# The last stage of two chained FFNs: 512 moving columns for all seven products of an output block

### Which function is being tuned?

```python
def _moe2_ref(x, w_in, w_out):
    h = x @ w_in
    beta = 1.0
    neg = h <= -beta
    pos = h >= beta
    g = np.where(pos, h, np.where(neg, 0.0, (h + beta) ** 2 / (4.0 * beta)))
    return (g @ w_out).astype(np.float32)
```

### What was edited?

In blocks 1 to 7 all seven products have the form of product 1: a matmul of 512 moving columns (high part x both weight parts, which land in the two halves of a bank) and one of 256. Each product has a bank of its own; the banks are a ring of eight, of which a block takes the next seven. The halves of each bank are added by VectorE in `empty_whole`, with two operations where there was one. Blocks 0 and 8 keep four banks. The emptying of a block moves up by one batch (two for block 0) in VectorE's program.

```diff
--- before.py
+++ after.py
@@ -75,7 +75,8 @@
 D_BANKS = (6, 7, 0)
 
 A_STEPS = (4, 6, 8, 9, 11, 13, 15)
-Y_BANKS = ((1, 6, 7, 0), (2, 3, 4, 5))
+Y_BANKS = (1, 6, 7, 0)
+RING = (2, 3, 4, 5, 1, 6, 7, 0)
 LATE = GROUPS - FPAIRS
 BATCHES = TWINS * SUB * FPAIRS // 2
 G_TAIL = 6
@@ -161,6 +162,17 @@
         wl_all = w_lo[:, :, :].rearrange("p j n -> p (j n)")
         A_COLS = OPS * HALF
         A_END = FPAIRS * A_COLS
+
+        tokens = TWINS * SUB
+
+        def whole(t):
+
+            return 0 < t < tokens - 1
+
+        def y_banks(t):
+
+            n = OPS if whole(t) else 4
+            return Y_BANKS if t == 0 else tuple(RING[(OPS * (t - 1) + k) % 8] for k in range(n))
 
         def a_slot(p, cols=A_COLS):
             return wh_all[:, A_COLS * p:A_COLS * p + cols], wl_all[:, A_COLS * p:A_COLS * p + cols]
@@ -307,6 +319,7 @@
         part_done = sem("part_done")
         s1_made = sem("s1_made")
         s1_added = sem("s1_added")
+        e_half = sem("e_half")
         e_made = sem("e_made")
         out_done = [sem(f"out_done{i}") for i in range(2)]
         out_end = sem("out_end")
@@ -768,29 +781,32 @@
 
             def out_banks(b):
                 t = b // (FPAIRS // 2)
-                return (ps[:, k, :].rearrange("p (h n) -> p h n", h=2) for k in Y_BANKS[t % 2])
-
-            def w_hi_part(at):
-                return wh_all[:, at:at + HALF]
+                return (ps[:, k, :].rearrange("p (h n) -> p h n", h=2) for k in y_banks(t))
+
+            def out_pair(b, i, k, bank):
+
+                t, q = divmod(b, FPAIRS // 2)
+                for j in range(2):
+                    if t == 0:
+                        pe.wait_ge(wo_split, 2 * q + j + 1)
+                    gh, gl = g_op(b, i, j)
+                    at = A_COLS * (2 * q + j) + HALF * k
+                    first, last = q == 0 and j == 0, q == FPAIRS // 2 - 1 and j == 1
+                    pe.matmul(bank, gh, w_both[:, :, at:at + HALF], start=first, stop=False, skip_group_check=True)
+                    mm = pe.matmul(bank[:, 0, :], gl, wh_all[:, at:at + HALF], start=False, stop=last,
+                                   skip_group_check=True)
+                return mm
 
             def out_1(b):
 
                 t, q = divmod(b, FPAIRS // 2)
-                y1, y26, y57, y34 = out_banks(b)
+                y1, *_ = out_banks(b)
                 pe.wait_ge(g2_split, b + 1)
                 if q == 0 and t == 1:
                     pe.wait_ge(gate_p, GROUPS - 1)
                 if q == 0 and t >= 2:
-                    pe.wait_ge(s1_added, t - 1)
-                for j in range(2):
-                    if t == 0:
-                        pe.wait_ge(wo_split, 2 * q + j + 1)
-                    gh, gl = g_op(b, A11, j)
-                    at = A_COLS * (2 * q + j) + HALF * B11
-                    first, last = q == 0 and j == 0, q == FPAIRS // 2 - 1 and j == 1
-                    pe.matmul(y1, gh, w_both[:, :, at:at + HALF], start=first, stop=False, skip_group_check=True)
-                    mm = pe.matmul(y1[:, 0, :], gl, w_hi_part(at), start=False, stop=last, skip_group_check=True)
-                mm.then_inc(part_done, 1)
+                    pe.wait_ge(e_made, 4 * (t - 1))
+                out_pair(b, A11, B11, y1).then_inc(part_done, 1)
 
             def out_2(b):
 
@@ -798,8 +814,8 @@
                 y1, y26, y57, y34 = out_banks(b)
                 if q == 0 and t == 0:
                     pe.wait_ge(c12_made, GROUPS - 2)
-                if q == 0 and t >= 2:
-                    pe.wait_ge(e_made, 4 * (t - 2) + 1)
+                if q == 0 and t > 0:
+                    pe.wait_ge(s1_added, t)
                 out_part(b, A12, B21, y26[:, 0, :], True)
 
             def out_6(b):
@@ -813,18 +829,40 @@
                 y1, y26, y57, y34 = out_banks(b)
                 if q == 0 and t == 0:
                     pe.wait_ge(c12_made, GROUPS - 1)
-                if q == 0 and t == 1:
-                    pe.wait_ge(gate_p, GROUPS)
-                if q == 0 and t >= 2:
-                    pe.wait_ge(e_made, 4 * (t - 2) + 3)
+                if q == 0 and t > 0:
+                    pe.wait_ge(e_made, 4 * (t - 1) + 1)
                 out_part(b, S1, T1, y57[:, 0, :], True)
                 out_part(b, S3, T3, y57[:, 1, :], False).then_inc(part_done, 1)
                 if q == 0 and t == 0:
                     pe.wait_ge(c12_made, GROUPS)
-                if q == 0 and t >= 2:
-                    pe.wait_ge(e_made, 4 * (t - 2) + 4)
                 out_part(b, S4, B22, y34[:, 0, :], True)
                 out_part(b, A22, T4, y34[:, 1, :], False).then_inc(part_done, 1)
+
+            def out_whole(b):
+
+                t, q = divmod(b, FPAIRS // 2)
+                y1, y2, y6, y5, y7, y3, y4 = out_banks(b)
+                out_1(b)
+                if q == 0 and t > 1:
+                    pe.wait_ge(s1_added, t)
+                out_pair(b, A12, B21, y2)
+                if q == 0 and t == 1:
+                    pe.wait_ge(gate_p, GROUPS)
+                elif q == 0:
+                    pe.wait_ge(e_made, 4 * (t - 1) + 1)
+                out_pair(b, S2, T2, y6).then_inc(part_done, 1)
+                out_pair(b, S1, T1, y5)
+                if q == 0 and t == 1:
+                    pe.wait_ge(s1_added, 1)
+                elif q == 0:
+                    pe.wait_ge(e_made, 4 * (t - 1) + 3)
+                out_pair(b, S3, T3, y7).then_inc(part_done, 1)
+                if q == 0 and t == 1:
+                    pe.wait_ge(e_made, 1)
+                out_pair(b, S4, B22, y3)
+                if q == 0:
+                    pe.wait_ge(e_made, 3 if t == 1 else 4 * (t - 1) + 4)
+                out_pair(b, A22, T4, y4).then_inc(part_done, 1)
 
             def keep_busy(n):
 
@@ -862,10 +900,13 @@
             groups()
             last_group_and_first_batch()
             for b in range(1, BATCHES):
-                out_1(b)
-                out_2(b)
-                out_6(b)
-                out_rest(b)
+                if whole(b // (FPAIRS // 2)):
+                    out_whole(b)
+                else:
+                    out_1(b)
+                    out_2(b)
+                    out_6(b)
+                    out_rest(b)
 
 
         @block.scalar
@@ -1035,7 +1076,7 @@
                     act.wait_ge(e_made, 4 * (t - 1) + 1)
                 else:
                     act.wait_ge(y_out, 16 * TILES)
-                act.copy(s1_sb, ps[:, Y_BANKS[t % 2][0], 0:HALF]).then_inc(s1_made, 1)
+                act.copy(s1_sb, ps[:, y_banks(t)[0], 0:HALF]).then_inc(s1_made, 1)
 
             def tile(T, first=False, last=False):
                 for s in range(CHUNKS):
@@ -1345,20 +1386,24 @@
                     dve.wait_ge(g2_hi_made, b + 1)
                     dve.tensor_tensor(lo, at, hi.bitcast(F32), ALU.subtract).then_inc(g2_split, 1)
 
-            def empty_out(t):
-
-                done = 4 * (4 * t + 3)
-                y26, y57, y34 = (ps[:, k, :].rearrange("p (h n) -> p h n", h=2) for k in Y_BANKS[t % 2][1:])
-                e = out_sb[t % 2].rearrange("p (k n) -> p k n", n=HALF)
+            def empty_first(t):
+
                 dve.wait_ge(s1_made, t + 1)
-                dve.tensor_tensor(s1_sb, s1_sb, ps[:, Y_BANKS[t % 2][0], HALF:2 * HALF], ALU.add).then_inc(s1_added, 1)
-                dve.wait_ge(part_done, done + 2)
+                dve.tensor_tensor(s1_sb, s1_sb, ps[:, y_banks(t)[0], HALF:2 * HALF], ALU.add).then_inc(s1_added, 1)
+                dve.wait_ge(part_done, 4 * (4 * t + 3) + 2)
                 dve.wait_ge(s1_added, t + 1)
                 if t >= 2:
                     dve.wait_ge(out_done[t % 2], 32 * (t // 2))
                 elif t == 1:
                     dve.wait_ge(gate_s, GROUPS)
                     dve.wait_ge(gs_out[0], 16 * GROUPS // 2)
+                return out_sb[t % 2].rearrange("p (k n) -> p k n", n=HALF)
+
+            def empty_out(t):
+
+                done = 4 * (4 * t + 3)
+                y26, y57, y34 = (ps[:, k, :].rearrange("p (h n) -> p h n", h=2) for k in y_banks(t)[1:])
+                e = empty_first(t)
                 dve.tensor_tensor(e[:, 0:5:4, :], s1_sb[:, None, :].broadcast_to([P, 2, HALF]), y26,
                                   ALU.add).then_inc(e_made, 1)
                 dve.wait_ge(part_done, done + 3)
@@ -1369,6 +1414,39 @@
                 dve.tensor_tensor(e[:, 3, :], e[:, 6, :], y57[:, 0, :], ALU.add).then_inc(e_made, 1)
                 dve.wait_ge(part_done, done + 4)
                 dve.tensor_tensor(e[:, 1:3, :], e[:, 5:7, :], y34, ALU.add).then_inc(e_made, 1)
+
+            def add_halves(to, x, banks, h, made):
+
+                i, k = banks
+                cols = slice(HALF * h, HALF * h + HALF)
+                if k == i + 1:
+                    dve.tensor_tensor(to, x, ps[:, i:k + 1, cols], ALU.add).then_inc(made, 1)
+                else:
```

(31 more changed lines are left out.)

### Where does the old version spend its time?

The page is one execution under the profiler, slowest core; times in us unless marked ns, Lnnn a source line. Parts: engine busy times, 40 slices in busy tenths (PEclk is TensorE's granted clock), DMA queues, the critical chain, the costliest instruction groups (busy, mean ns, idle before and its releaser), DMA issues.

```text
span 797.4 us, 14506 instructions
## 1 busy us (share of the span) xinstructions
PE 788.4 (99%) x6022; PEld 777.3 (97%) x6022; DVE 554.0 (69%) x940; ACT 321.4 (40%) x435; POOL 0.7 (0%) x6
## 2 busy tenths in 40 slices
PE   7999999999999999999999999999999999999998
PEld 6999999999999999999999999999999999999998
DVE  6988567546755664664555678768788899888883
ACT  6654123213313231321334446446778543333331
POOL 0000000000000000000000000000000000000000
PEclk9999999999999999999999999999999999999999
DMA  8453243234425333343132242342876447444421
GB/s 298 167 183 108 83 143 139 87 113 139 171 94 160 102 125 113 115 185 156 52 135 93 100 178 112 135 170 100 296 253 214 137 152 206 132 133 132 132 81 53
DMA packets 74658, 113.15 MB, mean 142 GB/s; under 512 B 6240, under 2 KB 47712, under 8 KB 74592
## 3 DMA queue, kind: packets, MB, share of 16 engines
q1 hardware_dynamic: 74160, 111.44, 41.7%
q10 hardware_dynamic: 432, 0.79, 0.3%
HBM read 69.21 MB, written 42.99 MB: 141 GB/s over the span
## 4 chain that ended last, share of the span: by engine, by line
PE 97%; DVE 1%; DMA 0%; ACT 0%; issue 0%; ACTq 0%
PE ps L637 9%; PE ps L638 8%; PE ps L639 8%; PE ps L618 8%; PE ps L620 8%; PE ps L619 8%; PE ps L671 7%; PE ps L674 7%; PE ps L673 7%; PE ps L765 6%; PE ps L766 6%; PE ps L764 6%; PE ps L791 2%; PE ps L579 1%; PE ps L792 1%; PE ps L547 1%
## 5 line engine op out<-in xcount | busy, mean ns | idle before, releaser
L930 ACT ACTIVATE raw<-ps 128x384 f32<-128x384 f32 x96 | 47.2, 492 | 259.3 <-PE ps L620 259.3
L637 PE MATMUL ps<-xg_hi,w_all 128*128 128x384 f32 x384 | 130.2, 339 | 0.0
L638 PE MATMUL ps<-xg_lo,w_all 128*128 128x384 f32 x384 | 128.3, 334 | 0.0
L639 PE MATMUL ps<-xg_hi,w_all 128*128 128x384 f32 x384 | 128.3, 334 | 0.0
L620 PE MATMUL ps<-xg_hi,w_all 128*128 128x384 f32 x380 | 127.0, 334 | 0.0
L618 PE MATMUL ps<-xg_hi,w_all 128*128 128x384 f32 x380 | 126.9, 334 | 0.0
L619 PE MATMUL ps<-xg_lo,w_all 128*128 128x384 f32 x380 | 126.9, 334 | 0.0
L1207 DVE CAST xg_hi<-raw 128x384 fp32r<-128x384 f32 x96 | 34.3, 357 | 77.0 <-PE ps L639 76.8
L765 PE MATMUL ps<-w_all,xg_hi 128*128 128x256 f32 x286 | 80.9, 283 | 0.0
L764 PE MATMUL ps<-w_all,xg_hi 128*128 128x256 f32 x286 | 80.9, 283 | 0.0
L766 PE MATMUL ps<-w_all,xg_lo 128*128 128x256 f32 x286 | 80.9, 283 | 0.0
(11 more groups left out here) (120 smaller groups left out, 1543.5 us busy)
## 6 DMA issues: line engine op xcount, KB each, us to landing
g_scratch<-raw SPq DMA_DIRECT2D x48, 384.0 KB, 2.5
raw<-g_scratch SPq DMA_DIRECT2D x144, 128.0 KB, 2.5
sums<-raw SPq DMA_DIRECT2D x16, 896.0 KB, 5.1
raw<-sums SPq DMA_DIRECT2D x16, 896.0 KB, 5.0
raw<-w_in SPq DMA_DIRECT2D x24, 256.0 KB, 3.5
raw<-w_out SPq DMA_DIRECT2D x24, 256.0 KB, 4.3
raw<-q_blocks SPq DMA_DIRECT2D x18, 256.0 KB, 4.9
raw<-v_blocks SPq DMA_DIRECT2D x18, 256.0 KB, 2.9
```

Of the source, the lines that this page charges most:

```text
L637: pe.matmul(bank, wh, gh, start=(s == 0), stop=False)
L638: pe.matmul(bank, wh, gl, start=False, stop=False)
L639: mm = pe.matmul(bank, wl, gh, start=False, stop=(s == CHUNKS - 1))
```

### How long did it take before?

| what | value |
| --- | --- |
| time, median of 3 runs | 800.12 us (799.28 to 800.34) |
| profiled execution | 799.16 us, its span 797.4 us |
| PE (TensorE matmul) busy in the span | 788.4 us (99%) |
| DVE (VectorE) busy in the span | 554.0 us (69%) |
| PE in 657.8 to 678.0 us (20.20 us) | 20.20 us busy, DVE 19.61 |
| PE in 698.0 to 718.0 us (20.00 us) | 20.00 us busy, DVE 16.36 |
| granted TensorE clock | 1.00 in the last stage |
| chain of waits from 620 us on | 99% on PE, last step DVE L1371, 0.69 us |
| pieces of L791 in that chain | 632.85 (batch 4), 637.93 (batch 5), then one batch each 5.03 us: 703.49, 708.51, 713.54 |

### What did the forecast say?

It took TensorE, which never rests in the last stage, as the bound, with new waits for banks VectorE empties: 800.1 - 2.4 (wider products) + 3.5 (steady blocks) + 2.9 (block 1) + 3.0 (block 2) = 807.1 us, range 803.6 to 810.8.

### Faster or slower?

New time over old: 1.0102, so slower.

The changed kernel takes 807.69 us (median of 5 runs, 806.95 to 808.72) against 800.12 us (799.28 to 800.35): ratio 1.0102, 95% interval 1.0091 to 1.0113, so 7.6 us slower. Two executions whose clock was granted at 0.60 and 0.755 over their whole span (1195 us, the kernel before beside an experiment; 964 us, the profiled execution of the last experiment) are left out of every ratio. The span of its profiled execution is 805.9 us against 797.4. PE has 5686 matmuls instead of 6022, and is busy 790.0 us, hardly more than before.

The account below looks back on a forecast made before the run.

Parts of the forecast that it names:

- The wider matmuls save 0.014 us a product, 2.4 us in all: Last stage, 28 batches of 6 products: each wide two-pair product saves about 0.014 us, 2.4 us and no more.
- Five steady blocks wait 0.7 us each on product 7, 3.5 us: Five steady blocks: product 7 wants its bank at 2.8 us, the adds end at 3.5; TensorE waits 3.5 us in all.
- Block 1 loses 2.9 us: Start of block 1: product 7 wants bank 1 at 635.8, free at 638.2; product 4 waits again; 2.9 us.
- Block 2 meets a VectorE that arrives 1.2 us late, 3.0 us: Start of block 2: VectorE, loaded with late gates, reaches the emptying about 1.2 us after the block begins; 3.0 us.
- VectorE's load, 19.4 of 20 us, just fits: Steady blocks: VectorE's load of about 13.6 + 5.8 = 19.4 of 20 us just fits.
- The terms of blocks 1 and 2 simply add up: Blocks 1 and 2: their losses of 2.9 and 3.0 us are summed as separate terms.
- The strongest way to the other side: Everywhere: VectorE keeps pace, no bank is waited for, only shorter products remain, 797.8 us; faster by over 0.2%: 0.05.

Follow-up runs that it names:

- the last experiment: Changed kernel with block 0 emptied before batch 5 is split, sums of batches 7 to 10 cut to 8 columns, and the store issued earlier: ratio 1.0067.

### Why the prediction came out right, and where its steps missed

The forecast was 807.1 us (803.6 to 810.8), and 807.7 us was measured. The main cause of the 7.6 us is the one it named: with seven of eight banks in use, a block wants the banks of the block before within its first batch, while VectorE, which now adds two halves per bank, has not emptied them. TensorE waited for these adds at the start of each of blocks 1 to 7, where it never waited before. Two measurements, each against a kernel before of 799.4 us, take it apart. With VectorE's added work put on the old two sets of four banks the kernel took 801.0 us, 1.6 us over before; and with the ring but without the second adds it took 801.7 us, with no wait left in blocks 3 to 7. Block 1 is the exception: it waits for block 0, which is emptied with single adds, so its 3.9 us come from the early want of the banks alone, and 3.8 of them stayed when the second adds were left out. From block 2 on it takes both, the ring and the long emptying.

- *The wider matmuls save 0.014 us a product, 2.4 us in all.* Right in kind, a little too small in two blocks: undisturbed batches went from 5.03 to 4.95 us in five blocks (0.08, as forecast) and to 4.85 us in two (0.18); over 28 batches about 3 us (20 x 0.08 + 8 x 0.18). The Trainium skill's page "Perfetto Trace Analysis", section "Optimizing Tensor Performance", says that larger matmuls are more efficient where possible; the trace agrees, by these 0.08 to 0.18 us a batch.
- *Five steady blocks wait 0.7 us each on product 7, 3.5 us.* Right product, right releaser, a little too small. Product 7 started 3.37 to 3.73 us after its block, where 3.5 was forecast. From the start of the pair before it to its own start it was 0.90 to 1.30 us in place of 0.353 (682.22 to 683.12, 763.83 to 765.13), so the wait cost 0.55 to 0.95 us, longest in block 7, plus 0.1 us at the restart. That makes 4.2 us in the five blocks against the 3.5, and 20 undisturbed batches there would have saved 2.3 us against the forecast's 1.7; the two misses nearly cancel. The net loss was 1.90 us, 1.8 by the forecast.
- *Block 1 loses 2.9 us.* Product 7 started at 638.56 where it would have at 635.90, near the forecast (2.66 us of the 2.9), but the block lost 3.93 us net, where the forecast less its own saving has 2.6. What the step lacked is the clock: after the 2.49 us standstill it was granted 0.55 over 3.8 us. With product 5 repeated to fill the standstill the clock stayed at 1.00 and the block was 1.07 us shorter; product 4 then waited too (0.27 us of idle time), as the step has it.
- *Block 2 meets a VectorE that arrives 1.2 us late, 3.0 us.* This is the step that failed in its mechanism. VectorE began the emptying at 657.24, level with the block's first matmul at 657.32, since TensorE had been held back more in block 1 than forecast; then it waited until 658.67 for a store to leave the memory that the output buffer takes. The block lost 2.33 us net, 2.7 by the forecast. With that store issued earlier the first add came 0.51 us after VectorE's arrival instead of 1.43, and the kernel took 806.2 us.
- *VectorE's load, 19.4 of 20 us, just fits.* It did: VectorE was busy 18.3 to 18.9 of 20 us in blocks 3 to 7, some less than forecast.
- *The terms of blocks 1 and 2 simply add up.* They do not. Emptying block 0 earlier took 2.9 us from block 1 and block 2 gave 3.15 back (808.5 us); filling the standstill took 1.07 and gave 0.61 back (807.8 us). From batch 4 to batch 12 the pair takes 45.5 to 47.0 us in every changed kernel that keeps both adds per bank, since the start of batch 12 (block 3) follows VectorE's first add of block 1's halves, the one that waits for the store. That add did not come earlier, counted from batch 4, when block 0 was emptied earlier (25.65 us both times): VectorE stood waiting for the load of batch 9 (0.75 us), and had a full program of 8.55 us from its landing to the emptying. The two blocks lost 6.26 us, where the forecast, 5.9 us less 0.7 saved, has 5.2. That they did not lie further apart is partly luck: part of the clock loss that was left out took the place of a wait put too high.
- *The strongest way to the other side was a VectorE that keeps pace.* With only half of the adds it does so in blocks 3 to 7, and they take 97.1 us instead of 100.5 before the change. These are the faster blocks which the change aimed at. The whole kernel still took 801.7 us against 799.4 before, and its output lacks the second halves.

On block 2 this much stays open: with block 0 emptied earlier, less work for VectorE and the earlier store together the kernel took 1.0067 times as long as before, some 805.0 us, but no trace shows which wait was left in block 2.

### What carries over to other kernels?

When products are given more banks, count from the first matmul of the next block how soon each bank is wanted again, and set against it the whole chain that empties it, from the moment the emptying engine gets there; the engine's busy share says little (18.66 of 20 us with no loss in blocks 3 to 7 on two sets of banks). The Trainium skill's page "Perfetto Trace Analysis", section "Optimizing Tensor Performance", wants independent groups in different banks so that emptying one overlaps the next group's matmuls; the runs agree with the second half of that sentence above all: giving one block seven of the eight banks cost 7.6 us, because the time in which a bank can be emptied shrank from a block of 20 us to some 3 us.

And when an engine ahead of the bound one is itself nearly full, as VectorE is here until 660 us, gains upstream are given back at its next fixed date: look for the event that the later start follows before adding up terms.

### What did the runs show of the hardware?

- The lower clock came after standstills of 2.4 to 2.5 us (the changed kernel, the one with half the adds, the ones with block 0 emptied earlier, with less work and with the store issued earlier) and not after rests of 1.4 us and less; in the changed kernel 0.8 us of work at 1.00 lay between. Kept away in the changed kernel, it gave 1.07 us back in its own block, 0.61 of them were lost again in the next, and the time of the kernel did not move beyond its noise (807.8 and 807.7 us).
- One and the same row of wide pairs ran at two paces, 4.85 or 4.95 us for 14 pairs, fixed from one block's start to the next, at a granted clock of 1.00. It changed only where a wait had come between. What chooses the pace is open.
